# Attention stage of a three-part pipeline: products grouped by shape, smaller state and expert-score products, unrolled tile loops, the split of expert 0's weights moved

**Profile.** The page is one execution under the profiler, slowest core; times in us unless marked ns, Lnnn a source line. Parts: engine busy times, 40 slices in busy tenths (PEclk is TensorE's granted clock), DMA queues, the critical chain, the costliest instruction groups (busy, mean ns, idle before and its releaser), DMA issues.

```text
span 799.9 us, 13364 instructions
## 1 busy us (share of the span) xinstructions
PE 708.6 (89%) x3664; PEld 561.5 (70%) x3665; DVE 379.3 (47%) x614; ACT 287.4 (36%) x439; POOL 137.9 (17%) x157
## 2 busy tenths in 40 slices
PE   2879994899999999987489999999999999999950
PEld 2657672688888888755368888888888888888840
DVE  4657556665556655513762354426244445322214
ACT  2112131564545645413052444426244435222240
POOL 0721301111011110041111011011110101101434
PEclk9969896999999999999589999999999999999985
DMA  7727816755576555447043172615326351111438
GB/s 246 247 99 292 292 53 224 226 180 191 197 256 205 200 195 187 141 153 267 31 157 119 51 251 69 219 39 190 112 69 220 108 181 51 30 49 39 131 119 288
DMA packets 42937, 127.48 MB, mean 159 GB/s; under 512 B 6463, under 2 KB 7487, under 8 KB 41351
## 3 DMA queue, kind: packets, MB, share of 16 engines
q1 hardware_dynamic: 28074, 90.58, 33.5%
q0 software_dynamic: 6640, 21.76, 8.7%
q10 hardware_dynamic: 8208, 14.95, 5.0%
HBM read 102.08 MB, written 25.19 MB: 159 GB/s over the span
## 4 chain that ended last, share of the span: by engine, by line
PE 85%; DVE 6%; DMA 3%; issue 3%; POOL 2%; ACT 1%; POOLq 0%; SPq 0%; DVEq 0%; ACTq 0%
PE bank L641 11%; PE bank L639 11%; PE bank L659 11%; PE bank L640 11%; PE bank L661 11%; PE bank L660 10%; PE bank L648 5%; PE bank L549 3%; PE bank L554 3%; PE bank L630 3%; PE bank L561 2%; PE bank L734 2%; POOL y_late L366 1%; PE bank L727 1%; PE bank L576 1%
## 5 line engine op out<-in xcount | busy, mean ns | idle before, releaser
L639 PE MATMUL bank<-W,xTh 128*128 x360 | 150.0, 417 | 4.9 <-DVE xTl L940 3.5
L641 PE MATMUL bank<-W,xTl 128*128 x360 | 143.8, 399 | 0.0
L659 PE MATMUL bank<-W,hTh 128*128 x360 | 142.6, 396 | 1.2 <-DVE yrow L951 1.2
L640 PE MATMUL bank<-W,xTh 128*128 x360 | 142.7, 396 | 0.0
L661 PE MATMUL bank<-W,hTl 128*128 x360 | 142.3, 395 | 0.0
L660 PE MATMUL bank<-W,hTh 128*128 x360 | 141.5, 393 | 0.0
L946 DVE TENSOR_TENSOR hTl<-bank,hTh 128x512 fp32r<-128x512 f32 x90 | 62.1, 690 | 109.9 <-ACT hTh L445 109.9
L441 ACT ACTIVATE hrow<-bank 128x512 f32<-128x512 f32 x90 | 53.8, 597 | 147.2 <-PE bank L641 147.2
L445 ACT CAST hTh<-bank 128x512 fp32r<-128x512 f32 x90 | 52.7, 586 | 146.6 <-PE bank L648 146.6
L359 POOL COPY picked_ids<-source 128x1 uint32 x45 | 19.0, 422 | 436.5 <-PE bank L630 436.5
L940 DVE TENSOR_TENSOR xTl<-bank,xTh 128x512 fp32r<-128x512 f32 x47 | 32.5, 692 | 120.1 <-ACT xTh L437 120.1
(11 more groups left out here) (152 smaller groups left out, 722.7 us busy)
## 6 DMA issues: line engine op xcount, KB each, us to landing
raw<-moe_w_dram SPq DMA_DIRECT2D x68, 512.0 KB, 6.0
x_all<-moe_w_dram SPq DMA_DIRECT2D x60, 512.0 KB, 5.9
qkv<-att_in_dram SPq DMA_DIRECT2D x12, 1024.0 KB, 6.1
ys_d<-yrow ACTq DMA_DIRECT2D x45, 256.0 KB, 2.1
ys_d<-zeros SPq DMA_DIRECT2D x2, 1792.0 KB, 11.0
x_d<-x_all SPq DMA_DIRECT2D x12, 256.0 KB, 5.9
x_d<-x_all ACTq DMA_DIRECT2D x12, 256.0 KB, 4.0
out_dram<-y_late SPq DMA_DIRECT2D x12, 256.0 KB, 3.9
```

Of the source, the lines that this page charges most:

```text
L639: pe.matmul(h_ps[half][:, :], xTh[:, k, :], hi, start=(k == 0), stop=False)
L640: pe.matmul(h_ps[half][:, :], xTh[:, k, :], lo, start=False, stop=False)
L641: last = pe.matmul(h_ps[half][:, :], xTl[:, k, :], hi, start=False, stop=(k == KD - 1))
L659: pe.matmul(y_ps[:, :], hTh[:, k, :], hi, start=(k == 0), stop=False)
```

**Starting point.**

| | us |
|---|---|
| median of 3 runs | 807.12 (805.97 to 809.1) |
| span of the profiled execution | 799.9 |
| TensorE busy | 708.6 (89%) |
| VectorE busy | 379.3 (47%) |
| ScalarE busy | 287.4 (36%) |
| GpSimd busy | 137.9 (17%) |

**Task.**

```python
# attention, per block of the sequence
intra = np.einsum('bhic,bhjc->bhij', qb, kb) * Dmask[None]      # Dmask[h,i,j] = lam[h] ** (i - j), i >= j
intra = np.einsum('bhij,bhjd->bhid', intra, vb)
inter = np.einsum('bhid,bhde->bhie', qb * lam_pow[None], kv_state)
out[:, :, sl] = intra + inter
kb_dec = kb * rev_pow[None]
kv_state = lam_block[None, :, None, None] * kv_state + np.einsum('bhsd,bhse->bhde', kb_dec, vb)
# first layer, x: 1536 x 512
logits = (x / (norm(x) + 1e-06)) @ (emb / (norm(emb) + 1e-06)).T / tau
expert_idx = np.argmax(logits, axis=1)
out[mask] = gate_w[mask, None] * (np.maximum(x[mask] @ w1[e], 0.0) @ w2[e])   # per expert e
# second layer: the same with noisy logits and the two best experts
```

**Patch.** In the tile's outputs, the four products with the state come first and the eight with the masked scores after them, where before they alternated. The update of the state is eight products of 64 columns, one for each head, in place of four of 128 columns that also held products across heads; VectorE advances a state block with one multiply-and-add where it used a multiply and an add. The expert embeddings are padded with zeros from 8 to 32 columns, and the scores of two tiles are computed side by side in a bank, in an alternating order. The hardware loops of the attention are unrolled, and the last two tiles have no state update. The split of expert 0's weights moves from GpSimd to ScalarE (high part) and VectorE (low part), one piece after each pair of tiles and three after the last. GpSimd clears the states and other constants that VectorE cleared before, and the copy of the powers and half of the mask loads are issued by ScalarE. Of functions that are rewritten, only the new lines are shown.

```diff
@@ -130,7 +130,8 @@
         qpow = sb("qpow", [P, HP, P], at=att)
         state = [sb(f"state{b}", [P, HP, P], at=att) for b in range(2)]
         squares = sb("squares", [P, D], at=att)
-        lgT = sb("lgT", [2 * E, TT, P], at=att)
+        lgT = sb("lgT", [2 * 32, TT, P], at=att)
+        lgA = lgT[:, 0:TT // 2, :]
         xT = [sb(f"xT{b}", [P, KD, P], at=att) for b in range(2)]
         att.close()
         inv = ExitStack()
...
@@ -204,6 +206,18 @@
         def split4(ap):
             return ap.rearrange("p (k t) -> p k t", k=4)
+        def load_mask(eng, b):
+            eng.dma_start(mask[b::SHIFTS, :, :],
+                          bass.AP(tensor=pow_d.tensor, offset=b * (H * ROW - 1) + P,
+                                  ap=[[H * ROW - SHIFTS, P // SHIFTS], [ROW, H], [1, P]])).then_inc(mask_in, 16)
+        def first_piece(c):
+            part = slice(c % 4 * PC, (c % 4 + 1) * PC)
+            return W[:, 0, c // 4 * 2, part], W[:, 0, c // 4 * 2 + 1, part]
+        PIECES = [(0,), (1,), (2,), (3,), (4,), (5, 6, 7)]
...
@@ -240,16 +253,12 @@
                              zeros[:, :].unsqueeze(1).to_broadcast([P, n, D])).then_inc(zeroed, 16)
             load_qkv(0, 0)
+            sp.dma_start(emb_s[:, 0, :], emb).then_inc(emb_in, 16)
             sp.wait_ge(pow_made, 1)
-            sp.dma_start(pow_d, powz[0:COPIES, :, :]).then_inc(pow_stored, 16)
             load_qkv(1, 1)
             sp.wait_ge(pow_stored, 16)
-            for b in range(SHIFTS):
-                sp.dma_start(mask[b::SHIFTS, :, :],
-                             bass.AP(tensor=pow_d.tensor, offset=b * (H * ROW - 1) + P,
-                                     ap=[[H * ROW - SHIFTS, P // SHIFTS], [ROW, H], [1, P]])).then_inc(mask_in, 16)
+            for b in range(0, SHIFTS, 2):
+                load_mask(sp, b)
             for j in range(2, 4):
...
             nc.gpsimd.affine_select(out=upper[:, :], in_=ones[:, :], compare_op=ALU.is_gt, fill=0.0, base=0,
                                     pattern=[[1, P]], channel_multiplier=-1).then_inc(consts_made, 1)
-            for c in range(8):
-                which, part = c // 4, slice((c % 4) * PC, (c % 4 + 1) * PC)
-                hi, lo = (W[:, 0, 2 * which + i, part] for i in range(2))
-                pool.wait_ge(raw_in[c % HERE], 16 * (c // HERE + 1))
-                nc.gpsimd.tensor_copy(hi, raw[c % HERE]).then_inc(pool_rounded, 1)
-                pool.wait_ge(pool_rounded, c + 1)
-                nc.gpsimd.tensor_tensor(out=lo, in0=raw[c % HERE], in1=hi, op=ALU.subtract).then_inc(first_split, 1)
+            for b in range(2):
+                nc.gpsimd.memset(state[b][:, :, :], 0.0).then_inc(state_cleared, 1)
+            nc.gpsimd.memset(zeros[:, :], 0.0).then_inc(zeros_made, 1)
+            for s, k in enumerate(TOPK):
+                nc.gpsimd.memset(scan_on[s][:, :, 1:], 1.0)
+                nc.gpsimd.memset(scan_on[s][:, :, 0:1], 0.0).then_inc(scans_made, 1)
...
@@ -395,31 +402,43 @@
         @block.scalar
         def _(act):
             act.wait_ge(pow_made, 1)
+            act.dma_start(pow_d, powz[0:COPIES, :, :]).then_inc(pow_stored, 16)
             for hh in range(2):
                 part = slice(hh * DH, (hh + 1) * DH)
                 nc.scalar.copy(qpow[part, :, :], powz[part, hh::2, P + 1:2 * P + 1]).then_inc(qpow_made, 1)
+            act.wait_ge(pow_stored, 16)
+            for b in range(1, SHIFTS, 2):
+                load_mask(act, b)
...
+            nc.scalar.copy(enT[:, :, 0:E], lg_ps[:, 0:KD * E].rearrange("p (k e) -> p k e", k=KD)).then_inc(emb_kept, 1)
+            def take_out(t):
+                act.wait_ge(out_done, t + 1)
+                nc.scalar.copy(xT[t % 2][:, :, :], split4(out_ps[:, :])).then_inc(x_out, 1)
+            def keep_x(t):
+                act.wait_ge(turn_done, t + 1)
+                nc.scalar.copy(x_all[:, t, :], turn_ps[:, :]).then_inc(x_kept, 1)
+                act.wait_ge(x_kept, t + 1)
+                nc.scalar.activation(squares[:, :], x_all[:, t, :], ACT.Square, accum_out=ssq[:, t:t + 1]).then_inc(x_sq, 1)
+            for m in range(TT // 2):
+                for b in range(2):
+                    take_out(2 * m + b)
+                for b in range(2):
+                    keep_x(2 * m + b)
+                for c in PIECES[m]:
+                    act.wait_ge(raw_in[c % HERE], 16 * (c // HERE + 1))
+                    nc.scalar.copy(first_piece(c)[0], raw[c % HERE]).then_inc(first_rounded, 1)
             act.sem_inc(rounded, 8)
...
+            def outputs(t):
+                j, b = t % 4, t % 2
+                pe.wait_ge(q_scaled, t + 1)
+                if t >= 2:
+                    pe.wait_ge(state_ready, t - 1)
+                else:
+                    pe.wait_ge(state_cleared, 2)
+                if t > 0:
+                    pe.wait_ge(x_out, t)
+                for pr in range(HP):
+                    pe.matmul(out_ps[:, pr * P:(pr + 1) * P], state[b][:, pr, :], qs[b][:, pr, :], start=(pr == 0),
+                              stop=False, skip_group_check=True)
+                pe.wait_ge(masked, t + 1)
+                for pr in range(HP):
+                    for hh in range(2):
+                        rows = slice(hh * DH, (hh + 1) * DH)
+                        c = slice(pr * P + hh * DH, pr * P + (hh + 1) * DH)
+                        last = pe.matmul(out_ps[rows, pr * P:(pr + 1) * P], qkv[j][:, 3, c], am[b][:, hh, pr, :],
+                                         start=False, stop=True, skip_group_check=True)
+                last.then_inc(out_done, 1)
+            def update(t):
+                j, b = t % 4, t % 2
+                pe.wait_ge(k_decayed, t + 1)
+                if t == 0:
+                    pe.wait_ge(upd_cleared, 1)
+                else:
+                    pe.wait_ge(state_ready, t)
+                for pr in range(HP):
+                    for hh in range(2):
+                        rows = slice(hh * DH, (hh + 1) * DH)
+                        c = slice(pr * P + hh * DH, pr * P + (hh + 1) * DH)
+                        last = pe.matmul(upd_ps[rows, c], kdec[b][:, 2 * pr + hh, :], qkv[j][:, 3, c],
+                                         start=True, stop=True, skip_group_check=True)
+                last.then_inc(upd_done, 1)
+            def turn(t):
+                pe.wait_ge(x_out, t + 1)
+                if t > 0:
+                    pe.wait_ge(x_kept, t)
                 for k in range(KD):
...
+                    last = pe.transpose(turn_ps[:, k * P:(k + 1) * P], xT[t % 2][:, k, :], ident[:, :])
                 last.then_inc(turn_done, 1)
...
+            def score_experts(m):
+                if m > 0:
+                    pe.wait_ge(lg_kept, m)
+                pe.wait_ge(x_out, 2 * m + 2)
                 for k in range(KD):
...
                     for b in range(2):
...
+                        last = pe.matmul(lg_ps[32 * b:32 * b + 32, 0:P], enT[:, k, :], xT[b][:, k, :], start=(k == 0),
+                                         stop=(k == KD - 1), skip_group_check=True)
+                last.then_inc(lg_done, 1)
+            for t in range(2):
+                scores(t)
             pe.wait_ge(emb_unit, 1)
             for k in range(KD):
                 last = pe.transpose(lg_ps[:, k * E:(k + 1) * E], emb_s[:, 1, k * P:(k + 1) * P], ident[0:E, 0:E])
             last.then_inc(emb_turned, 1)
             pe.wait_ge(emb_kept, 1)
...
+            for m in range(TT // 2):
+                more = m < TT // 2 - 1
+                outputs(2 * m)
+                if more:
+                    update(2 * m)
+                outputs(2 * m + 1)
+                if more:
+                    update(2 * m + 1)
+                turn(2 * m)
+                if more:
+                    scores(2 * m + 2)
+                turn(2 * m + 1)
+                score_experts(m)
+                if more:
+                    scores(2 * m + 3)
+            pe.wait_ge(lg_kept, TT // 2)
+            for m in range(TT // 2):
...
 
-            nc.vector.memset(zeros[:, :], 0.0).then_inc(zeros_made, 1)
             nc.vector.memset(powz[:, :, 0:P], 0.0)
-            nc.vector.memset(powz[:, :, P:P + 1], 1.0)
-            for b in range(2):
-                nc.vector.memset(state[b][:, :, :], 0.0).then_inc(state_ready, 1)
-            for s, k in enumerate(TOPK):
-                step(nc.vector.memset(scan_on[s][:, :, :], 1.0))
-                nc.vector.memset(scan_on[s][:, :, 0:1], 0.0)
+            step(nc.vector.memset(powz[:, :, P:P + 1], 1.0))
 
             dve.wait_ge(lam_in, 16)
...
+                nc.vector.tensor_tensor(out=qs[b][:, :, :], in0=split4(qkv[j][:, 0, :]), in1=qpow[:, :, :],
+                                        op=ALU.mult).then_inc(q_scaled, 1)
+            def decay_k(t):
+                j, b = t % 4, t % 2
+                nc.vector.tensor_tensor(out=kdec[b][:, :, :], in0=qkv[j][:, 2, :].rearrange("p (h d) -> p h d", h=H),
```

(138 more changed lines are left out.)

13 lines of the change are left out of this document (removed).

**Forecast.** The prediction took TensorE to bound the attention where it is at full clock, with waits for VectorE between. Its terms, 29 + 6 - 4 - 4 - 5 = 22 us off, gave 785 us, range 774 to 797.

**Outcome.** The kernel now needs 4.6% less time.

| | before | after |
|---|---|---|
| median, us | 806.55 (801.67 to 809.1, 4 runs) | 767.62 (763.06 to 769.5, 4 runs) |
| ratio | 1 | 0.9537 (95% interval 0.9498 to 0.9576) |
| profiled execution's own time, us | 801.67 | 763.06 |
| span of the profiled execution, us | 799.9 | 761.2 |
| first output of the attention, us | 21.10 | 17.14 |

Of the 38.7 us between the two spans, 34.4 are there when the first gather is issued. It divides into three: the first output starts 4.0 us earlier; the stretch from there to the last product of the attention (the one that turns the expert scores) is 99.1 us before and 65.0 after, 34.1 less; and the way from that product to the routing's first search for the maxima is 1.4 us before and 5.0 after, 3.6 more. The other 4.3 us come behind the gather, in code that the change leaves alone.

A forecast was written before the change was run, and what follows sets the result against it.

The forecast's parts named there:

- 29 us for the products: TensorE's attention products: grouped outputs, half-width state update and paired expert scores together save 29 us by busy times.
- 6 for TensorE's waits for VectorE: Attention, before the outputs: TensorE's idle time of 11.7 us should fall by about 6 us.
- 4 for ScalarE: Attention: waiting for scores and copies comes back on a shorter stage, costing about 4 us.
- 5 for transfers: Attention: a faster stage soon waits for its inputs from the transfers, costing about 5 us.
- 4 for weights split late: Between attention and routing: three pieces of expert 0 split behind the last tiles cost about 4 us.
- 18 us off the alternating outputs: Attention outputs: two alternating shapes took 52.2 us; grouped, about 17 us each, saving 18 us.
- For the update I had 5: Attention, state update on TensorE: products at half width should save about 5 us.
- For the expert scores I had 6: End of the attention part: pairing the expert scores should save about 6 us, half of 12.5 us.
- A GpSimd that no longer splits weights leaves VectorE freer: Attention: with unrolled loops, this was to cut TensorE's idle time before the outputs by about 6 us.
- Unrolled loops: Attention loops: unrolling was to help free VectorE, within the same 6 us as GpSimd's dropped split; no separate size.
- The way to a slower kernel: Attention: TensorE pausing in each tile keeps a clock of 0.66 or less, losing 27 us, about 812 us; slower: chance 0.03.

**Why the prediction was wrong.**

I forecast 785 us (774 to 797), a saving of 22 us; 39 came. The direction and the place were right, and the main cause of the measured outcome is the one I put first: TensorE's products in the attention, grouped, fewer and narrower. With the old products and the old state update that belongs to them put back into the changed kernel it took 785.4 us in place of 767.6, and with the new ones alone put into the kernel before, that fell from 802.1 to 776.8 us. A pair of tiles at full clock went from 13.43 to 9.86 us. The sum was wrong in its sizes: it had 29 us for the products and 6 for TensorE's waits for VectorE, less 4 for ScalarE, 5 for transfers and 4 for weights split late, and nothing for the start of the attention.

- **The step that failed first: 29 us for the products, from busy times.** In its place stand about 33. TensorE was busy for 31 us less in the attention, and 1.6 us that it lost at a lower clock behind the wait for tile 11 belong to the transfers. Of the 33, about 24 are the products at full clock: a pair of tiles is 13.43 - 9.86 = 3.57 us shorter, 3.88 without the 0.31 that the new pair stands idle, over six pairs 23.3, and 0.9 for the two updates left out. The other 9 or so are products that no longer run slowly, at the lower clock or in the first microseconds. I named the lower clock, but put no term for getting it back; the busy times that I took held it, and they also counted overlaps twice (by the same rows the groups fell by 38.0).
- **Within that term** the outputs were too high at full clock and the update too low. I took 18 us off the alternating outputs; a product with the state and its two with the masked scores took 0.42 + 0.37 = 0.79 us at full clock, grouped they take (1.09 + 1.05) / 4 = 0.535, and over 48 of them that is at most 12.2 us. For the update I had 5: I halved its time for half the width, but eight narrow products take 0.47 us where the four wide ones took 1.09, and ten updates are left of twelve, so 12 x 1.09 - 10 x 0.47 = 8.4. For the expert scores I had 6, and 0.97 + 0.97 us in each pair became 1.00, 5.6 in all.
- **The start, no term at all.** The first output starts 4.0 us earlier. It isn't the mask loads: the masks are in at 17.0 us in both kernels, since the copy of the powers, now issued by ScalarE, took 5.2 us and not 3.7. Before, VectorE scaled queries and keys and masked the scores behind the masks' arrival, and TensorE waited for it until 21.1 us; now the queries are scaled ahead of the masks, and the products with the state start at 17.14 us beside the masking.
- **TensorE's waits.** For VectorE I took 6 us off, and all of the 7.6 behind the first output went. For ScalarE I charged 4, and 2.3 came (2.0 before the outputs, 0.3 net before the transposes). For transfers I charged 5: the wait for tile 11 cost 2.4 us idle and 1.6 at a lower clock, and with 3.6 MB of clears moved away the first gather came 4.4 us earlier. The late pieces were near, 4 said and 3.6 measured. 33 + 7.6 - 2.3 - 4.0 gives about the 34.1 us measured in the attention, where my terms gave 26; with the start's 4.0 and the 4.3 us behind the first gather (below), that is the miss of 17 us.
- **"A GpSimd that no longer splits weights leaves VectorE freer": true beside the old products only.** Moving the split took 12.8 us off the unrolled old kernel. In the changed kernel, with the split put back on GpSimd, it took 764.0 us, no more than the changed kernel's 767.6. There TensorE waited 3.8 us for the masking in place of none, part of it was taken up by the wait for the inputs of tile 11, which came 3.4 us later, and the 3.6 us of the way into the routing, made by three pieces behind the last tiles, went. So moving the split adds nothing to the other changes. That those others, VectorE's order above all, are what makes the waits short in the changed kernel is likely but not shown: with the new products alone they were 13.8 us.
- **Unrolled loops.** I let them help VectorE. Alone in the old kernel, 802.3 beside 805.9 us, interval 0.9945 to 1.0017: nothing that can be told.
- **The way to a slower kernel**, a TensorE that pauses in each tile and stays at a clock of 0.66, did not come: TensorE does pause, 0.31 us in each pair, and the clock was 1.00 from 20 to 60 us.

What stays open: 4.3 of the 38.7 us between the spans lie behind the first gather. At the start of the second layer TensorE's products still took 0.43 us each up to 408.8 us before, about 17 us after the routing's products began, while after they took 0.23 from about 12 us on. From the first gather to the end the profiled executions of the eight kernels took 660.7 to 669.4 us, so this moves by several us from kernel to kernel, in code that all of them share. I can't say that the change made it. The same holds for the new products alone, where the medians show 25 us and the attention's trace 16.

**What to carry to other kernels.**

Add the steady period of a stage and its excess apart: the period says what the products are worth, and the excess over whole periods (99.1 - 6 x 13.43 = 18.5 us here, 5.8 after) says what waits and the clock may give back with them. Take idle time and busy time from one stretch, each moment counted once; sums over groups of instructions count overlaps twice. Savings of two causes in one stage are not added: here moving the split was worth 13 us in the old kernel and nothing in the new one. And before work is moved out of a bound stage, look at what runs where it lands: moving the clears won 4.4 us before the first gather and lost them behind it.

**What the runs showed of the hardware.**

In every group seen here, VectorE's operations were slowed by GpSimd's split when both their inputs lay in the core's buffer memory, and not otherwise. With the split beside them the multiply of the state took 766 ns on average against 420, of the queries 958 against 688, and single ones took up to 2.8 us; the masking (one input in a bank) took 684 against 685 and the addition to the state 418 against 419. The Trainium skill, "SBUF — State Buffer", section "Who interferes with whom", states this rule, that a VectorE instruction with two inputs there contends with a GpSimd instruction that reads there; the traces agree in every group. The new multiply-and-add of the state reads a bank and took 341 ns without GpSimd's split and 342 with it, in the changed kernel and in the one with the split put back.

Alternating a product of 128 columns with two on halves of the array cost more than the same products in groups: 0.79 against 0.535 us at full clock. The Trainium skill, "TensorEngine Tiling (Array Packing)", section "Key Properties", says that a change of the tiling mode drains the engine; the difference agrees with that, though no run here isolates the drain.

A granted clock that fell stayed low for a while after work came back: in the kernel before, TensorE idled for 5.8 us until 44.3 us, was at 0.50 (1.2 GHz) from 44 to 52, 0.75 on average from 52 to 56, and at full clock (2.4 GHz) from 56; its products show the change at 54.15. From 44.28 to there they took 9.9 us for what takes 6 x 0.79 + 1.09 = 5.8 at full clock. The wait for VectorE was paid nearly twice.

The transfers reached 409 GB/s over 16 us, at an engine share of 1.02, well over the 292 GB/s that I read as near the limit from a window of 20 us of before. Within that window, from 76 to 80 us, it had already been 419.
